# The last batch's routing ahead of the first expert's weight splits, and the experts' halves swapped

### What is the reference?

```python
def _attn_ref(q, k, v, mem_k, mem_v):          # q, k, v: (4, 8, 768, 64), 8 memory keys
    chunk, left_ctx, right_ctx = (32, 16, 8)
    ...
        scores = scale * np.matmul(q_c, k_full.transpose(0, 1, 3, 2))
        scores = scores - np.max(scores, axis=-1, keepdims=True)
        a = np.exp(scores)
        a = a / (np.sum(a, axis=-1, keepdims=True) + 1e-09)
        out[:, :, c_start:c_end] = np.matmul(a, v_full)

def _moe_ref(x, modality_id, w_gate, modality_bias, w1, w2):   # x: (3072, 512), 8 experts, F = 1024
    logits = x @ w_gate + modality_bias[modality_id]
    e_idx = np.argmax(logits, axis=1)
    ...                                        # gate_w: softmax weight of the chosen expert
    for e in range(E):
        mask = e_idx == e
        if not mask.any():
            continue
        h = np.maximum(x[mask] @ w1[e], 0.0)
        out[mask] = gate_w[mask, None] * (h @ w2[e])

def _moe2_ref(x, w_in, w_out):                 # w_in: (512, 2048), w_out: (2048, 512)
    h = x @ w_in
    g = np.where(h > 0.0, h, alpha * (np.exp(np.minimum(h, 0.0)) - 1.0))
    return (g @ w_out).astype(np.float32)
```

### What was edited?

Rank r uses half r%2 (before (r+1)%2), and attention's buffers lie in the upper half. The last batch's logits, choice, ranks and slots stand ahead of rank 0's splits in VectorE's, ScalarE's and TensorE's programs; the low parts of W2 come behind the table of the items' rows. The transfers of rank 0's W2 are issued by SyncE behind the first rows. The copies of an item's tags are ScalarE's. GpSimd's wait before W_in follows the new parity.

```diff
@@ -304,7 +304,7 @@
 
         def first_w_at(n):
 
-            return RANK + HALF * (2 * (n // PIECES)) + PIECE * (n % PIECES)
+            return HALF * (2 * (n // PIECES)) + PIECE * (n % PIECES)
 
         def first_raw(n):
 
@@ -352,6 +352,8 @@
             first = sp.value_load(first_row[0:1, 0:1], min_val=0, max_val=XS_ROWS - REGION)
             for i in range(FIRST_ITEMS):
                 sp.dma_start(rows[i], xs[bass.ds(first + P * i, P), :]).then_inc(rows_loaded[i], 16)
+            for n in range(PIECES):
+                sp.dma_start(*w2_piece(w2, first_raw(PIECES + n), e, n)).then_inc(first_staged[PIECES + n], 16)
 
 
             def load(i, j):
@@ -437,10 +439,6 @@
                 scatter(b)
 
 
-            pool.wait_ge(first_known, 2)
-            e = pool.value_load(first_expert[0:1, 0:1], min_val=0, max_val=E - 1)
-            for n in range(PIECES):
-                pool.dma_start(*w2_piece(w2, first_raw(PIECES + n), e, n)).then_inc(first_staged[PIECES + n], 16)
             scatter(BATCH - 1)
 
             def split(r):
@@ -457,7 +455,7 @@
                         wait_alone(pool, h_done, 2 * end + 1, pool_seen)
                     if n == PIECES:
                         wait_alone(pool, layer2_done, end + 1, pool_seen)
-                    at = ((r + 1) % 2) * RANK + HALF * (2 * (n // PIECES)) + PIECE * (n % PIECES)
+                    at = (r % 2) * RANK + HALF * (2 * (n // PIECES)) + PIECE * (n % PIECES)
                     high, low = W[:, at:at + PIECE], W[:, at + HALF:at + HALF + PIECE]
                     pool.wait_ge(staged[n % 2], 16 * (PIECES * (r - 1) + n // 2 + 1))
                     nc.gpsimd.tensor_scalar(high, staging[n % 2][:, :], 1.0, 0.0, ALU.mult, ALU.add).then_inc(split_high, 1)
@@ -478,7 +476,7 @@
 
             for n in range(2):
                 pool.dma_start(*w_in_piece(w_in, staging, n)).then_inc(in_staged[n], 16)
-            end = pool.value_load(rank_end[0:1, bass.ds(ranks - ranks % 2, 1)], min_val=0, max_val=N_ITEMS)
+            end = pool.value_load(rank_end[0:1, bass.ds(ranks - 1 + ranks % 2, 1)], min_val=0, max_val=N_ITEMS)
             wait_alone(pool, layer2_done, end + 1, pool_seen)
             for n in range(LAST_PIECES):
                 high, low = W[:, PIECE * n:PIECE * n + PIECE], W[:, PART + PIECE * n:PART + PIECE * n + PIECE]
@@ -624,7 +622,7 @@
                 done.then_inc(rows_turned, 1)
 
             def offset_of(rank):
-                return ((rank + 1) % 2) * RANK
+                return (rank % 2) * RANK
 
             def w_cols(at, n):
                 return W[:, at:at + n] if isinstance(at, int) else W[:, bass.ds(at, n)]
@@ -684,20 +682,20 @@
                 layer2(i - 1, 1 - j, before_rank)
 
 
+            ranks_in(BATCH - 1)
             turn_rows(0, 0, 0)
+            count(BATCH - 1)
             pe.wait_ge(xh_ready, 1)
             pe.wait_ge(xl_ready, 1)
-            layer1(0, RANK, 0, by_piece=True)
-            ranks_in(BATCH - 1)
-            layer1(0, RANK, 1)
+            layer1(0, 0, 0, by_piece=True)
+            layer1(0, 0, 1)
             turn_rows(1, 1, 0)
-            count(BATCH - 1)
             pe.wait_ge(xh_ready, 2)
             pe.wait_ge(xl_ready, 2)
             pe.wait_ge(h_ready, 1)
-            layer1(1, RANK, 0)
+            layer1(1, 0, 0)
             turn_h(0, 0)
-            layer1(1, RANK, 1)
+            layer1(1, 0, 1)
             layer2(0, 0, 0)
             turn_h(1, 1)
             layer2(1, 1, 0)
@@ -836,6 +834,7 @@
             def high_x(i, j):
                 act.wait_ge(rows_turned, i + 1)
                 nc.scalar.activation(xh[j].rearrange("p k s -> p (k s)"), psX[:, :], ACT.Copy).then_inc(xh_ready, 1)
+                nc.scalar.activation(tags[:, bass.ds(2 * i, 2)], rows[j][:, D:ROW], ACT.Copy).then_inc(tags_ready, 1)
 
             def relu(i, j, n):
                 act.wait_ge(h_done, 2 * i + n + 2)
@@ -848,6 +847,7 @@
             def store(i):
 
                 act.wait_ge(y_ready, i + 2)
+                nc.scalar.activation(y[:, D:D + 1], tags[:, bass.ds(2 * i + 1, 1)], ACT.Copy).then_inc(id_ready, 1)
                 act.wait_ge(id_ready, i + 1)
                 dst = act.value_load(item_dst[0:1, bass.ds(i, 1)], min_val=0, max_val=N_TOK)
                 act.dma_start(ys[bass.ds(dst, P), :], y).then_inc(y_stored, 16)
@@ -871,9 +871,9 @@
 
 
             high_w(0)
+            weigh(BATCH - 1)
+            high_w(1)
             high_x(0, 0)
-            high_w(1)
-            weigh(BATCH - 1)
             relu(0, 0, 0)
             high_w(2)
             relu(0, 0, 1)
@@ -1091,7 +1091,6 @@
                 dve.wait_ge(xh_ready, i + 1)
                 nc.vector.tensor_tensor(xl[j].rearrange("p k s -> p (k s)"), psX[:, :],
                                         xh[j].rearrange("p k s -> p (k s)").bitcast(F32), ALU.subtract).then_inc(xl_ready, 1)
-                nc.vector.tensor_copy(tags[:, bass.ds(2 * i, 2)], rows[j][:, D:ROW]).then_inc(tags_ready, 1)
 
             def low_h(i):
                 dve.wait_ge(hh_ready, i + 1)
@@ -1107,19 +1106,15 @@
                     dve.wait_ge(y_stored, 16 * (i + 1))
                 dve.wait_ge(tags_ready, i + 1)
                 nc.vector.tensor_scalar(y[:, 0:D], psY[j][:, :], tags[:, bass.ds(2 * i, 1)], None, ALU.mult).then_inc(y_ready, 1)
-                nc.vector.tensor_copy(y[:, D:D + 1], tags[:, bass.ds(2 * i + 1, 1)]).then_inc(id_ready, 1)
-
+
+            take_logits(BATCH - 1)
+            choose(BATCH - 1)
+            tag(BATCH - 1)
+            take_ranks(BATCH - 1)
+            place(BATCH - 1)
             low_w(0)
             low_x(0, 0)
             low_w(1)
-            take_logits(BATCH - 1)
-            choose(BATCH - 1)
-            tag(BATCH - 1)
-            low_w(2)
-            take_ranks(BATCH - 1)
-            place(BATCH - 1)
-            low_x(1, 1)
-            low_w(3)
 
 
             c = Chain(dve, tables)
@@ -1134,9 +1129,6 @@
             c.link(nc.vector.tensor_tensor_scan(end_rest, ones_row, tiles_rest, 0.0, ALU.mult, ALU.add))
             c.link(nc.vector.tensor_scalar(n_items, end_rest[:, E - 1:E], tiles_first, None, ALU.add))
             nc.vector.tensor_scalar(live[:, 0:1], end_rest[:, E - 1:E], tiles_first, None, ALU.add).then_inc(live_known, 1)
-
-            low_h(0)
-
             c.link(nc.vector.tensor_tensor(end_e, end_rest, not_first, ALU.mult))
             c.link(nc.vector.tensor_scalar(end_e, end_e, tiles_first, None, ALU.add))
             c.link(nc.vector.tensor_tensor(start_e, end_e, tiles_e, ALU.subtract))
@@ -1148,6 +1140,8 @@
             def over_ranks(r):
                 return r.unsqueeze(1).to_broadcast([1, E, E])
 
+
+            low_x(1, 1)
 
             c.link(nc.vector.tensor_tensor(passed, over_items(end_e), item_id, ALU.is_le))
             c.link(nc.vector.tensor_tensor(begun, over_items(start_e), item_id, ALU.is_le))
@@ -1157,6 +1151,10 @@
             c.link(nc.vector.tensor_scalar(at_live, item_id[:, :, 0], n_items, None, ALU.is_lt))
             c.link(nc.vector.tensor_tensor(at_live, at_live, item_at, ALU.mult))
             nc.vector.tensor_tensor(item_row, it_sum, at_live, ALU.add).then_inc(rows_known, 1)
+
+            low_w(2)
+            low_w(3)
+            low_h(0)
 
 
             c.link(nc.vector.tensor_scalar(used, tiles_e, 1.0, None, ALU.min))
@@ -1282,11 +1280,11 @@
     ctx = ExitStack()
     with ctx:
         with ExitStack() as plain:
-            parts = [plain.enter_context(nc.sbuf_tensor(f"W_plain{n}", [P, cols], F32)) for n, cols in enumerate((RANK, HALF, HALF, HALF, HALF))]
+            parts = [plain.enter_context(nc.sbuf_tensor(f"W_plain{n}", [P, cols], F32)) for n, cols in enumerate((HALF, HALF, HALF, HALF, RANK))]
             mem = plain.enter_context(nc.sbuf_tensor("mem", [P, MEM_COLS], F32))
         W, mem_r = (ctx.enter_context(nc.sbuf_tensor(name, [P, n], F32R)) for name, n in (("W", 4 * PART), ("mem_r", MEM_COLS)))
         staging = [ctx.enter_context(nc.sbuf_tensor(f"staging{j}", [P, PIECE], F32)) for j in range(2)]
-        program(nc, args, out, dram, mem, mem_r, parts[0], (parts[2], parts[4]), W, staging)
+        program(nc, args, out, dram, mem, mem_r, parts[4], (parts[1], parts[3]), W, staging)
 
 
 _INS = ["qk", "v", "moe_modality_id", "moe_w_gate", "moe_modality_bias", "moe_w1", "moe_w2", "moe2_w_in", "moe2_w_out"]
```

### What does the profiler show before the change?

One profiled execution on the slowest core, in us unless ns is written; L12 is line 12 of the kernel. 1 busy time (PEld: TensorE's weight loads), 2 busy tenths in 40 slices (PEclk: granted clock), 3 DMA queues, 4 the chain that ended last, 5 costly groups with the idle time before them and its releaser, 6 DMA issues.

```text
span 1056.3 us, 16496 instructions
## 1 busy us (share of the span) xinstructions
PE 988.2 (94%) x5904; PEld 809.6 (77%) x5905; DVE 466.1 (44%) x844; ACT 259.3 (25%) x405; POOL 175.5 (17%) x122
## 2 busy tenths in 40 slices
PE   5988677999999999996899999999999999999995
PEld 4877555788888888885688888888888888888884
DVE  5765564422222322224754545454454545445442
ACT  2433331222222222222122223222222222222220
POOL 3022225600064640003700100010010001001001
PEclk9999878999999999999999999999999999999998
DMA  7999837411143341111201101010110101001001
GB/s 258 334 339 322 295 102 218 163 49 40 40 129 120 98 141 40 42 68 52 88 1 40 40 1 41 1 40 1 41 40 0 40 0 40 0 0 40 1 1 40
DMA packets 29773, 88.26 MB, mean 84 GB/s; under 512 B 4512, under 2 KB 4512, under 8 KB 29728
## 3 DMA queue, kind: packets, MB, share of 16 engines
q1 hardware_dynamic: 16432, 49.27, 14.0%
q0 software_dynamic: 8736, 31.49, 8.7%
q10 hardware_dynamic: 4560, 6.88, 1.7%
HBM read 66.08 MB, written 21.54 MB: 83 GB/s over the span
## 4 chain that ended last, share of the span: by engine, by line
PE 83%; DMA 6%; DVE 5%; SPq 2%; issue 2%; ACT 2%; POOL 1%; ACTq 0%; DVEq 0%; POOLq 0%
PE duo L759 8%; PE duo L760 8%; PE duo L761 8%; PE duo L639 4%; PE duo L640 4%; PE duo L641 4%; PE solo L655 4%; PE solo L657 4%; PE solo L656 4%; PE solo L767 4%; PE duo L769 4%; PE duo L767 4%; PE duo L768 4%; PE solo L769 4%; PE solo L768 4%; DMA W_plain<-in_qk 3%
## 5 line engine op out<-in xcount | busy, mean ns | idle before, releaser
L759 PE MATMUL duo<-mem_r,W 128*128 128x512 f32 x384 | 154.4, 402 | 6.3 <-DVE mem L1258 6.3
L760 PE MATMUL duo<-mem_r,W 128*128 128x512 f32 x384 | 152.3, 397 | 0.0
L761 PE MATMUL duo<-mem_r,W 128*128 128x512 f32 x384 | 151.6, 395 | 0.0
L928 ACT ACTIVATE mem<-mem 128x512 f32<-128x512 f32 x96 | 60.7, 632 | 292.6 <-DVE mem L1253 292.6
L1253 DVE TENSOR_SCALAR mem<-duo 128x512 f32<-128x512 f32 x96 | 66.4, 691 | 132.2 <-PE duo L761 131.5
L510 POOL DMA_INDIRECT out<-staging,mem x24 | 23.4, 974 | 503.6 <-DVE staging L1244 499.0
L1260 DVE TENSOR_TENSOR mem_r<-mem,mem_r 128x512 fp32r<-128x512 f32 x96 | 69.0, 719 | 66.9 <-ACT mem_r L930 66.9
L639 PE MATMUL duo<-W,mem_r 128*128 (+1 forms) x208 | 86.9, 418 | 5.9 <-DVE mem_r L1092 3.5
L930 ACT ACTIVATE mem_r<-mem 128x512 fp32r<-128x512 f32 x96 | 60.6, 632 | 127.9 <-DVE mem L1258 127.9
L759 PEld LDWEIGHTS duo<-mem_r,W 128*128 128x128 f32 x384 | 72.7, 189 | 24.1 <-issue 7.9
L842 ACT ACTIVATE mem<-duo 128x512 f32<-128x512 f32 x52 | 31.1, 598 | 234.2 <-PE duo L641 234.2
(11 more groups left out here) (185 smaller groups left out, 1559.9 us busy)
## 6 DMA issues: line engine op xcount, KB each, us to landing
W_plain<-in_qk SPq DMA_DIRECT2D x48, 384.0 KB, 5.5
W_plain<-in_v SPq DMA_DIRECT2D x48, 260.0 KB, 4.9
staging<-in_moe_w POOLq DMA_DIRECT2D x8, 1024.0 KB, 6.9
mem<-xs SPq DMA_DIRECT2D x27, 257.0 KB, 2.7
ys<-mem ACTq DMA_DIRECT2D x26, 256.5 KB, 3.7
mem<-ys SPq DMA_DIRECT2D x6, 1026.0 KB, 5.4
staging<-in_moe_w_in POOLq DMA_DIRECT2D x4, 1024.0 KB, 6.5
staging<-in_moe_w_out POOLq DMA_DIRECT2D x4, 1024.0 KB, 6.3
```

Source lines behind the costliest of these rows:

```text
L759: nc.tensor.matmul(psA[f % 2], w_in_at(0, kk, f), gxh[j][:, kk, :], start=(kk == 0), stop=False)
L760: nc.tensor.matmul(psA[f % 2], w_in_at(0, kk, f), gxl[j][:, kk, :], start=False, stop=False)
L761: done = nc.tensor.matmul(psA[f % 2], w_in_at(1, kk, f), gxh[j][:, kk, :], start=False, stop=(kk == KD - 1))
```

### How fast was the old version?

| | us |
|---|---|
| median of 3 runs | 1063.08 (1061.63 to 1064.17) |
| the profiled execution | 1058.07 |
| its span in the profile | 1056.3 |
| TensorE (PE) busy | 988.2 (94%) |
| VectorE (DVE) busy | 466.1 (44%) |
| ScalarE (ACT) busy | 259.3 (25%) |
| GpSimd (POOL) busy | 175.5 (17%) |

### Faster or slower?

Slower: a run takes 1.0% more time than it did.

| | before | after |
|---|---|---|
| median of the runs, us | 1062.88 (4 runs, 1061.63 to 1064.17) | 1074.30 (4 runs, 1070.16 to 1075.55) |
| span in the profile, us | 1056.3 | 1074.0 |
| ratio, 95% interval | 1 | 1.0101 (1.0071 to 1.0130) |

A forecast was written before the change was run, and what follows sets the result against it. Two hand-overs were taken to bound the kernel where the change acts: attention to the experts, and the experts to the last network. Sum: 1063 + 23 (loss at the second) - 8 (gain at the first) = 1078 us, range 1068 to 1088.

The forecast's parts named there:

- 23 us lost behind the experts: Hand-over from experts to last network: W_in waits for the last item, GpSimd does eight pieces in a row; about 23 us lost.
- 8 us won at the front: Hand-over from attention to experts: last batch's ranks come some 16 us earlier; estimated gain of 8 us.
- some 7 us for the first W_in piece: Start of the last network: TensorE waits about 7 us for the first W_in piece.
- VectorE's 8 us per block: Last network: VectorE's steps, stretched to 3.24 us while GpSimd works, yield one hidden block per 8 us.
- about six blocks through by 556 us: Last network: about six blocks through by 556 us after, four by 522 before; two blocks worth about 11 us of TensorE.
- The forecast cadence: Last network while GpSimd splits: one hidden block per 8 us, set by VectorE's stretched steps.
- the mechanism that the forecast priced at 23 us: Last network's start: eight GpSimd pieces, some 60 us instead of 30, partly hidden, with VectorE at 8 us per block.
- the earlier counts: Front: ranks some 16 us earlier, so counts, pad rows and third item's rows, landed at 174.53 us, can come earlier.
- the second item's layer 2: Front: W2's splits stand behind the tables, so this layer ends not much before 167 us.
- The strongest way to the other side: Front gives 15 us; slowed VectorE chain, not splits, starts the last network, only 13 lost; 1061 us; chance of faster 0.06.

### Why was the prediction right, and which terms were off?

**The main cause.** The experts work on items of 128 rows each; three experts have tokens, called ranks 0, 1 and 2. Swapping the halves put the last expert, rank 2, into the lower half, where the last network's W_in has to go. GpSimd's four W_in pieces, hidden before under rank 2's items (350.89 to 380.63 us), then ran behind the last item and pushed the four W_out pieces back: 61.0 us of splits in place of 29.6, and 588.4 us in place of 564.4 from the last item to the end, 24.0 us more. The kernel before with this swap alone took 1083.25 us against 1060.43; the changed kernel with only W_in moved to the other half, so that its splits run early again, took 1049.28 us, and with all halves back 1050.29 us. The new order at the front is a gain, which the swap more than eats.

**The side and the size.** The forecast was 1078 us, 1068 to 1088; 1074.3 us were measured. It was summed as 23 us lost behind the experts and 8 us won at the front. The loss is 24.0 us in the trace, and 25.1 us (20.4 to 29.9) by the runs of the kernel before with the swap alone. The gain at the front is 9.5 us (6.3 to 12.8, from the ratio 0.9910 of the kernel with the halves back), so the 8 us lie inside what was measured. Both terms came out near their size, but each in part by another way than the forecast told, and to that extent by luck.

**The step of the loss that was told wrongly.** The prediction had TensorE wait some 7 us for the first W_in piece, and took VectorE's 8 us per block (the work on 128 hidden columns) for the rest. The first wait was 6.8 us. But the longer wait was not in it: TensorE's program puts the first down-step (the product of a block with W_out) behind the third up-step (the product with W_in), and that down-step stood still for 20.1 us until W_out's first piece was split, the fifth of eight. VectorE's timeline after shows it from its side (what ended the idle time is in brackets):

```profile
511.83 0.69 DVE L1251 TENSOR_SCALAR mem<-duo 128x512 f32<-128x512 f32 x1
...
532.40 0.69 DVE L1251 TENSOR_SCALAR mem<-duo 128x512 f32<-128x512 f32 x1 [12.74 <-PE duo L759]
```

VectorE had no block for 12.7 us. The two waits for GpSimd and one of 1.4 us for VectorE add up to 28.3 us, against 6.3 us of waits before: 22.0 of the 24.0 us. The forecast had about six blocks through by 556 us, which on its scale is 64 us behind the last item's end; there were five, and the sixth came 1.5 us later, and they came by another way: a gap of 20.6 us between the starts of two blocks (511.83 and 532.40), then blocks as fast as 4.0 us. The forecast cadence is real, though: when the pieces were split in turn, which removes the 20.1 us wait, blocks came every 8.0 us, seven were through at that point, and 14.7 of the 24.0 us stayed. So the mechanism that the forecast priced at 23 us is worth 14.7 in that run, and the wait that it left out made up the difference. Both limits have the same origin, the four W_in pieces behind the last item.

**The front.** The prediction expected the earlier counts to bring the third item's rows earlier, and took the second item's layer 2, which would end not much before 167 us, as the next limit. The counts did come earlier: the last batch's logits are taken 2.6 us behind attention's end (18.0 before). But the rows were hardly the limit: TensorE waited 1.7 us for them before and not at all after, and with the swap alone, in the old order, not at all either. The second item's layer 2 ended at 172.9 us before and 171.7 after, and at 169.1 us with the halves back. Where the gain lies is seen best in that last kernel, whose last item ended 9.2 us earlier than before: the first item's layer 1 starts 1.8 us earlier (134.8 against 136.6 us), the way from there to the third item's takes 36.4 us in place of 40.4, and the way from there to the last item's end 311.4 in place of 314.9.

The last of these shares is the TensorE clock, which the 8 us did not hold. The windows before (us, busy time and count of TensorE, its weight loads, VectorE, ScalarE and GpSimd, granted clock, DMA share, GB/s):

```profile
177.00:182.00 5.00, 5.00 (x15) 4.05 (x16) 0.76 (x1) 0.38 (x1) 4.60 (x4) 0.66 0.58 94
182.00:187.00 5.00, 3.19 (x17) 2.45 (x16) 1.48 (x2) 1.30 (x3) 4.67 (x3) 1.00 0.60 226
187.00:192.00 5.00, 5.00 (x21) 4.08 (x20) 2.25 (x3) 0.60 (x1) 4.92 (x2) 0.66 0.90 292
```

and after:

```profile
174.00:179.00 5.00, 5.00 (x22) 4.10 (x23) 0.00 (x0) 0.60 (x1) 4.60 (x4) 1.00 0.72 154
179.00:184.00 5.00, 3.18 (x16) 2.44 (x16) 1.35 (x2) 1.38 (x4) 4.67 (x3) 1.00 0.59 219
184.00:189.00 5.00, 5.00 (x30) 4.20 (x29) 1.23 (x1) 1.92 (x3) 4.92 (x2) 1.00 0.85 264
```

Before, TensorE ran parts of the third and fourth items at the lower of its two clock levels (a mean of 0.66 in two windows); after, these windows are at 1.00, and from the third item's start to the last item's end it took 311.7 us in place of 314.9 (16 matmuls lasted 0.55 us or more on this way before, and none after; at the full clock one takes 0.4). Not all of that is the order's: the same way took 313.4 us with the old order and the swap alone, and 313.4 us with the new order and the pieces in turn. Why the clock fell in one execution and not in another was not tried, nor how the 9.5 us divide among the earlier routing, the later W2 and the tag copies.

**The strongest way to the other side** was told as a loss of only 13 us, on the ground that VectorE's chain and not the splits sets the start of the last network, with a gain of 15 us at the front. The run with the splits in turn shows the half of truth in it: with the wait for W_out's first piece gone, VectorE's chain sets the pace behind the first W_in piece, and 14.7 us are lost, 7.0 of them in the wait for that piece; that kernel took 1064.18 us against 1060.43. In the order that the change has, the wait for W_out's first piece comes on top. The front won 9.5 us and not 15.

### What carries over to other kernels?

Where stages alternate between two buffers, the parity of the last stage decides whether the next phase's first load can be hidden, and it depends on the data (here three experts had tokens): count the stages in the trace before the halves are renamed, and follow the wait of each first user to its new value. No run here had another number of experts. A gain in one place and a loss in another came in one change; run with one of them undone, the kernel was 10 us faster than before. When a wait gets shorter, look at whether what it waits for came earlier: here the wait for the first item's rows fell from 9.8 to 2.2 us, and in these two executions the rows came no earlier (134.04 and 135.37 us). When several pieces wait in line on one engine, look at which piece the consumer's program needs second, not only first.

### What did the runs show of the hardware?

VectorE's fp32 subtraction of a constant from SBUF to SBUF, 128x512, took 0.43 us alone and up to 3.27 us while GpSimd split; the subtraction of two SBUF tiles took 0.69 and 1.9 to 3.6 us; the operation with one input in PSUM and one in SBUF took 0.69 us in both cases. GpSimd's own subtraction of 128x2048 rose only from 4.6 to 4.9 us. The Trainium skill's page "SBUF — State Buffer", section "Who interferes with whom", says that VectorE and GpSimd share one pair of ports, that whoever issues first holds it for its whole instruction while the other is blocked, and that a VectorE instruction with at most one SBUF input outside its two-port modes stays free of it. The traces agree with the wait: a VectorE subtraction of a constant that began at 513.22 us ended at 516.37, 0.3 us behind GpSimd's running instruction (516.08). They agree with the last point too, since the operation with one input in SBUF and one in PSUM kept its time. That the subtraction of a constant, with one SBUF input, was in a two-port mode is not shown; its 0.43 us against 0.69 of the others fits. The long waits were VectorE's; GpSimd's subtraction lost some 0.3 us.

In the changed kernel TensorE did nothing from 505 to 515 us, and the granted clock was 0.50, its lower level, in the ten microseconds that followed. The first twelve matmuls behind the 20.1 us wait followed each other at 0.43 us, and so did seven behind the 6.8 us wait, where 0.24 us is the spacing at full clock; the kernel before has eight such matmuls in this part. Eleven more make about 2.1 us (11 x 0.19). With the 22.0 us of waits this gives 24.1 us, beside the 24.0 us by which the stretch grew.
